# A float32 network of attention, a gated layer and eight experts on one core: a reordered opening, ranks summed by TensorE, and an earlier turn of h

## Chip, core and metric

One core of one Trainium2 chip. The time is the device time of one execution in microseconds, from launch to end; lower is better. The core's engines run their own instruction queues and meet only at semaphores: TensorE (PE; its weight loads are listed as PEld), VectorE (DVE), ScalarE (ACT), GpSimd (POOL) and SyncE (SP), which here only issues DMAs.

## The reference

```python
# attention, per image (8) and head (8): 576 queries, 72 keys = means of 8 neighbours, width 64
scores = q @ mean8(k).T / 8;  attn = softmax(scores);  a = attn @ mean8(v)
x = a, heads side by side                      # 4608 tokens x 512
x = silu(x @ w_in) @ w_out                     # 512 -> 2048 -> 512
active = x @ w_skip > 0                        # tokens that go to an expert
logits = x @ w_gate                            # 8 experts, e = argmax
out = x + active * max_prob * (relu(x @ w1[e]) @ w2[e])   # w1: 512x1024, w2: 1024x512
```

Every large product is made of three float32r products of high and low parts (`PASSES`: hi*hi, hi*lo, lo*hi). A high part is ScalarE's rounding copy, a low part the difference, taken by VectorE or, for w_in and w_out, by GpSimd.

## The kernel before, in words

Line numbers are those of the profile. There are two blocks of code, each with a queue for every engine; between them all engines meet at a barrier.

**First block, block 0 to 11 of 384 tokens, first half of the hidden layer (steps of FA=6).** The order is written out by hand for each engine. Step s = 6b+f makes twelve up-products of 384 columns (`up`, L729) into `p_h`, ScalarE's silu (L1020, L1022), the low part `low_g` (L1175) and, two steps later, nine down-products (`down`, L759). Between them stand turns of the attention for later tokens: `transpose_q` and `copy_qT`, `scores`, `shift` (maximum and difference on VectorE), `exp` (ScalarE), `invert` (VectorE), `normalise` (GpSimd, L1451), `transpose_probs` and `copy_pT`, `values`, and `high_x`, `low_x`. An image has five tiles (n, t) of queries. Its keys are folded from eight to one by three additions (`fold_keys`, VectorE, L1125 to L1130) and its values likewise on GpSimd (`fold_values`), except that the second half of image 0's values is folded on VectorE (`fold_first_values`). For later blocks the turns are in `third`; for block 0 they are in each engine's function `opening`, by turn p = 4f to 4f+3, and before it comes a straight list of calls. SP issues loads in one order, with waits of its own: `load_weight(i)` waits for the low part that frees its stage, `load_keys`/`load_values` for the fold that frees `raw`, `load_queries` for the transpose three tiles before. In block 0 weights come as 12 pieces, w_in and w_out of a chunk of hidden units in turn.

**Second half (steps of FB=10).** Blocks 0 to 11 again, the tokens' x read back from memory. While block b is made, VectorE adds the halves of y for block b-1 (`add_y`), makes 27 dot products with w_skip and w_gate (`dot`, L1269), and then `choose(b-1)` at step f=7 (logits less their maximum, argmax, a 0/1 `mask` of 3 tiles x 8 experts). At f=8 TensorE makes `rank(b-1)` (L771): the products of `mask` with a strictly triangular matrix `before` and with `ones`. `find_place` (L1306 to L1316) sums the tiles' counts one after the other into `base`, adds and masks the rank, and gives each token its row in its expert's list; GpSimd scatters the rows (L1492). For the last block the scores come from TensorE (`turn_last`, `score_last`, L791). After its find_place come `count_tiles` (15 small steps), six of expert 0's eight low parts (L259), and on SP four pads of the lists, the first load of list rows, and four pads more (L525 to L535). Weights of an expert are eight pieces of 128x1024, 0 to 3 of w1 and 4 to 7 of w2; expert 0's are loaded in the order `FIRST_ORDER` = 0, 1, 4, 2, 5, 3, 6, 7.

**Second block, the experts.** For each expert a loop over tiles of 128 listed tokens. A tile on TensorE: 12 products for half 0 of h, 12 for half 1 (L1643), in which `transpose_h(0)` (L1635) stands ahead of the ninth, `transpose_rows` of the next tile (L1624), then 24 products for y (L1654), with `transpose_h(1)` ahead of the fifth. ScalarE makes relu (L1686) and the high parts of the turned h (L1692), VectorE the low parts (L1739), the gate, `token_i` (L1752, the token's index for the store, after a wait for the store before) and, in the next tile, `result` (L1731); GpSimd stores it by an indirect DMA (L1778). Between two experts ScalarE makes high parts (L1670) and VectorE low parts (L259) of eight pieces.

Of the kernel before, what the change touches and what calls it, by code (L numbers as in the profile page):

```python
# [37 lines left out]
NR = 8  # L38
# [50 lines left out]

def value_turn(n, half):  # L90

    return 1 if n == 0 else 2 * n + half
# [37 lines left out]
def network(nc, q, k, v, w_in, w_out, w_skip, w_gate, w1, w2, out):  # L130
# [15 lines left out]
    base = mem.put("base", [P, BJ + 1, NE])  # L146
# [57 lines left out]
    mask = route_mem.put("mask", [P, BJ, NE])  # L204
# [38 lines left out]
    with ExitStack() as ctx:  # L243
# [13 lines left out]

        def take_low(e, i):
            return nc.vector.tensor_tensor(ew[e % 2][1][i][:], e_raw[i][:], ew[e % 2][0][i][:].bitcast(F32), ALU.subtract)  # L259

        with ExitStack() as banks:
# [16 lines left out]
            v_first = sem("v_first")  # L278
# [46 lines left out]
            def _(sp):  # L325
# [9 lines left out]
                def load_keys(n, half):  # L335
                    if half == 1:
                        sp.wait_ge(k_summed, 2 * n + 1)
                    elif n == 2:
                        sp.wait_ge(k_summed, 1)
                    else:  # L340
                        sp.wait_ge(v_summed, value_turn(n - 1, 1))
                    sp.dma_start(raw[:], pooled(k_v, n, half)).then_inc(raw_in, 16)

                def load_values(n, half):
                    if half == 0:
                        sp.wait_ge(k_summed, 2 * n + 2)
# [12 lines left out]
                def load_weight(i):  # L359

                    f = i // 2
# [5 lines left out]
                    if i % 2 == 0:  # L367
# [31 lines left out]
                def opening(f):  # L399

                    if f == 0:
                        load_weight(7)
                        load_keys(2, 0)
                        load_queries(1, 3)
                        load_weight(8)
                    if f == 1:
# [3 lines left out]
                        store_x(0)  # L410
                        store_x(1)
                        load_weight(11)
                    if f == 2:
                        load_queries(2, 0)
                        load_queries(2, 1)
                        load_keys(2, 1)
                        store_x(2)
                    if f == 3:
                        load_queries(2, 2)
                        load_values(2, 0)  # L420
                    if f == 4:
                        load_queries(2, 3)
                        load_values(2, 1)
# [10 lines left out]
                load_weight(0)  # L434
                load_weight(1)
                load_queries(0, 4)
                load_first(3, k_v, 1, 0)
                load_first(4, k_v, 1, 1)
# [6 lines left out]
                load_queries(1, 2)  # L445
                load_first(5, v_v, 1, 0)
                load_weight(6)
# [68 lines left out]
                for i in range(2):  # L516
                    sp.wait_ge(lo_done, i + 1)
                    load_piece(sp, 1, i)
                store_y(NB - 1)
                sp.wait_ge(ends_ready, 1)  # L520
# [17 lines left out]
            def _(pe):  # L538
                def transpose_keys(n):
                    pe.wait_ge(k_summed, 2 * n + 2)  # L540
# [52 lines left out]
                def opening(p):  # L593

                    if p in (0, 1):
                        transpose_probs(0, 3, p)
                    if p == 2:
                        transpose_probs(0, 4, 0)
                    if p == 3:
                        transpose_probs(0, 4, 1)  # L600
                        pe.wait_ge(x_lo_done, UNITS * 2)
                        transpose_keys(1)
                    if p == 4:
                        pe.wait_ge(k_blk_ready, 2)
                        transpose_q(1, 0)
                    if p == 5:
                        scores(1, 0, 0)
                        pe.wait_ge(qT_copied, NT + 1)
                        transpose_q(1, 1)
                    if p == 6:  # L610
                        scores(1, 0, 1)
                        pe.wait_ge(qT_copied, NT + 2)
                        values(2, 0)
                    if p == 7:
                        scores(1, 1, 0)
                        values(2, 1)
                    if p == 8:
                        scores(1, 1, 1)
                        pe.wait_ge(x_lo_done, UNITS * 3)
                        transpose_q(1, 2)  # L620
                    if p == 9:
                        scores(1, 2, 0)
                        pe.wait_ge(qT_copied, NT + 3)
                        transpose_q(1, 3)
                    if p == 10:
                        scores(1, 2, 1)
                    if p == 11:
                        scores(1, 3, 0)
                        pe.wait_ge(qT_copied, NT + 4)
                        transpose_q(1, 4)  # L630
                    if p == 12:
                        scores(1, 3, 1)
                    if p in (13, 14):
                        scores(1, 4, p - 13)
                        transpose_probs(1, 0, p - 13)
                    if p == 15:
                        transpose_probs(1, 1, 0)
                        pe.wait_ge(qT_copied, NT + 5)
                        transpose_keys(2)
                    if p == 16:  # L640
                        transpose_probs(1, 1, 1)
                        pe.wait_ge(k_blk_ready, 3)
                        transpose_q(2, 0)
                    if p == 17:
                        scores(2, 0, 0)
                        pe.wait_ge(qT_copied, 2 * NT + 1)
                        transpose_q(2, 1)
                    if p == 18:
                        scores(2, 0, 1)
                        pe.wait_ge(qT_copied, 2 * NT + 2)  # L650
                        values(3, 0)
                    if p == 19:
                        scores(2, 1, 0)
                    if p == 20:
                        scores(2, 1, 1)
                        values(3, 1)
                    if p == 21:
                        pe.wait_ge(x_lo_done, UNITS * 4)
                        transpose_q(2, 2)
                    if p == 22:  # L660
                        transpose_probs(1, 2, 0)
# [1146 lines left out]
```

## Time and profile before

| | us |
|---|---|
| median of 3 runs | 1427.43 |
| lowest, highest of them | 1423.52, 3377.54 |
| profiled execution, its time | 1425.02 |
| its span, first to last instruction | 1423.2 |
| TensorE busy | 1337.0 |
| VectorE busy | 741.9 |
| ScalarE busy | 503.6 |
| GpSimd busy | 232.1 |
| mean granted TensorE clock | 0.975 |

The busy times are shares of the span of one profiled execution. Times of rows are counted from the span's start. A matmul row's length holds its tail, which overlaps the next; the distance of two starts is what one takes from the engine.

### The profile page before, as it was taken

To read this page: it belongs to the slowest core of one execution; us is meant where nothing else is said; L and a number is where in the kernel's file an instruction comes from. 1 tells how busy PE (TensorE), PEld (TensorE's weight loads), DVE (VectorE), ACT (ScalarE), POOL (GpSimd) and SP (SyncE) were. 2 spreads that over 40 slices of the span, in tenths; PEclk is the share of its full clock that TensorE was granted. 3 is DMA by queue.
4 is the path that set the end of the run, shared out by engine and by line. 5 is a ranking of instruction groups with operands and counts; after the bars stand their busy time and mean duration, and the time that the engine had idled before them with its cause. 6 is when DMAs were issued, how large, how long until landed. Compare 5 with 4: busy or idle time off the path is not lost. (4 is left out here: it accounts for less than half of the span.)

```text
span 1423.2 us, 20252 instructions
## 1 busy us (share of the span) xinstructions
PE 1337.0 (94%) x7016; PEld 1149.5 (81%) x7016; DVE 741.9 (52%) x1767; ACT 503.6 (35%) x960; POOL 232.1 (16%) x210
## 2 busy tenths in 40 slices
PE   5689999999999999999999999999588999999897
PEld 4567888888888899999999999999476777777676
DVE  6565565554541135656676565676676222223743
ACT  3445454553553232121222212123274222223733
POOL 3543543412320110000000000000100000000000
PEclk9789999999999999999999999999789999999999
DMA  9626656445412382321022332121487111111721
GB/s 206 158 70 172 160 143 156 130 136 134 121 66 75 118 291 87 113 100 59 31 89 101 111 112 74 41 81 68 166 290 263 38 45 37 45 38 45 273 76 39
DMA packets 136032, 162.22 MB, mean 114 GB/s; under 512 B 45042, under 2 KB 90098, under 8 KB 135952
## 3 DMA queue, kind: packets, MB, share of 16 engines
q1 hardware_dynamic: 130832, 148.99, 34.2%
q0 software_dynamic: 5120, 12.19, 2.3%
q8 instruction: 47, 0.77, 0.2%
q14 instruction: 33, 0.27, 0.1%
HBM read 109.05 MB, written 56.98 MB: 117 GB/s over the span
## 5 line engine op out<-in xcount | busy, mean ns | idle before, releaser
L729 PE MATMUL p_h<-x_hi,win_hi 128*128 128x384 f32 x768 | 266.1, 347 | 0.0
L1175 DVE TENSOR_TENSOR g_lo<-g_full,g_hi 128x384 fp32r<-128x384 f32 x192 | 119.5, 623 | 276.9 <-ACT g_hi L1022 276.9
L729 PE MATMUL p_h<-x_hi,win_lo 128*128 128x384 f32 x768 | 260.3, 339 | 0.0
L729 PE MATMUL p_h<-x_lo,win_hi 128*128 128x384 f32 x768 | 259.4, 338 | 0.0
L1020 ACT ACTIVATE g_full<-p_h 128x384 f32<-128x384 f32 x192 | 94.0, 490 | 406.7 <-PE p_h L729 406.5
L759 PE MATMUL p_y<-wout_hi,g_hi 128*128 128x512 f32 x576 | 232.2, 403 | 0.0
L759 PE MATMUL p_y<-wout_hi,g_lo 128*128 128x512 f32 x576 | 227.5, 395 | 0.0
L759 PE MATMUL p_y<-wout_lo,g_hi 128*128 128x512 f32 x576 | 227.2, 394 | 0.0
L1654 PE MATMUL pe_y<-e,hT 128*128 128x512 f32 x672 | 173.6, 408 | 16.4 <-DVE hT L1739 16.4
L1269 DVE CUSTOM_DVE_ANT_0 product<-rows,w_score 128x512 f32<-128x512 f32 x297 | 186.8, 688 | 0.0
L1643 PE MATMUL pe_h<-e,exT 128*128 128x512 f32 x672 | 170.8, 403 | 2.0 <-DVE exT L1726 2.0
L1654 PEld LDWEIGHTS pe_y<-e,hT 128*128 128x128 f32 x672 | 124.4, 192 | 48.1 <-DVE result L1731 12.8
L729 PEld LDWEIGHTS p_h<-x_hi,win_hi 128*128 128x128 f32 x768 | 145.7, 190 | 9.1 <-issue 3.1
L1643 PEld LDWEIGHTS pe_h<-e,exT 128*128 128x128 f32 x672 | 126.2, 191 | 30.6 <-issue 2.4
L729 PEld LDWEIGHTS p_h<-x_lo,win_hi 128*128 128x128 f32 x768 | 145.6, 190 | 5.8
L729 PEld LDWEIGHTS p_h<-x_hi,win_lo 128*128 128x128 f32 x768 | 145.3, 189 | 0.0
L759 PEld LDWEIGHTS p_y<-wout_hi,g_lo 128*128 128x128 f32 x576 | 108.5, 188 | 24.0
L759 PEld LDWEIGHTS p_y<-wout_hi,g_hi 128*128 128x128 f32 x576 | 108.8, 189 | 19.6 <-issue 2.8
L759 PEld LDWEIGHTS p_y<-wout_lo,g_hi 128*128 128x128 f32 x576 | 108.7, 189 | 17.5
L1492 POOL DMA_INDIRECT lists<-rows,place_i x36 | 36.1, 1003 | 481.2 <-DVE place_i L1316 434.8
L1739 DVE TENSOR_TENSOR hT<-pe_hT,hT 128x512 fp32r<-128x512 f32 x56 | 38.7, 691 | 140.9 <-ACT hT L1692 140.9
L1022 ACT ACTIVATE g_hi<-p_h 128x384 fp32r<-128x384 f32 x192 | 93.7, 488 | 0.0
(163 smaller groups left out, 1430.9 us busy)
## 6 DMA issues: line engine op xcount, KB each, us to landing
e_raw<-in_moe_w SPq DMA_DIRECT2D x64, 512.0 KB, 5.1
xT_hi<-x_hi SPq DMA_DIRECT2D x24, 384.0 KB, 4.0
xT_lo<-x_lo SPq DMA_DIRECT2D x24, 384.0 KB, 4.7
y_half<-y_sb SPq DMA_DIRECT2D x12, 768.0 KB, 5.1
x_hi<-xT_hi SPq DMA_DIRECT2D x12, 768.0 KB, 6.2
x_lo<-xT_lo SPq DMA_DIRECT2D x12, 768.0 KB, 7.9
rows<-y_half SPq DMA_DIRECT2D x12, 768.0 KB, 4.6
out<-rows SPq DMA_DIRECT2D x12, 768.0 KB, 4.4
```

The lines of the kernel that those rows point to most:

```text
L729: last = nc.tensor.matmul(p_h[s % 2][:, 0:BT], win[pw][:, slot, ch * P:(ch + 1) * P], x[px][:, ch, cols], start=ch == 0 and i == 0, stop=c ...
L759: last = nc.tensor.matmul(p_y[:, j, :], g[s % G_RING][pg][:, j * P:(j + 1) * P], wout[pw][:, slot_of(f), :], start=f == first_f and i == 0 ...
L1020: nc.scalar.activation(g_full[s % 2][:], p_h[s % 2][:, 0:BT], ACT.Silu)
L1022: nc.scalar.activation(g[s % G_RING][0][:], p_h[s % 2][:, 0:BT], ACT.Silu).then_inc(g_hi_done, 1)
L1175: nc.vector.tensor_tensor(g[s % G_RING][1][:], g_full[s % 2][:], g[s % G_RING][0][:].bitcast(F32), ALU.subtract).then_inc(g_lo_done, 1)
L1269: nc.vector.tensor_tensor_reduce(out=product[:, i % 2, :], in0=rows[b % 2][:, j, 0:DM], in1=w_score[:, n, :], scale=1.0, scalar=0.0, op0=A ...
L1492: nc.gpsimd.indirect_dma_start(out=lists[:, :], out_offset=bass.IndirectOffsetOnAxis(place_i[:, j:j + 1], 0), in_=rows[b % 2][:, j, :], in ...
L1643: last = nc.tensor.matmul(p_h[:, half, :], exT[px][:, ch, :], w1_p(e, pw, ch, half), start=n == 0, stop=n == 3 * DC - 1)
L1654: last = nc.tensor.matmul(p_y[:], hT[ph][:, f, :], w2_p(e, pw, f), start=half == 0 and n == 0, stop=half == 1 and n == 11)
L1739: nc.vector.tensor_tensor(hT[1][:, half * 4:half * 4 + 4, :], p_hT[:, half], hT[0][:, half * 4:half * 4 + 4, :].bitcast(F32), ALU.subtract ...
```

## The change

All parts come together.

1. The opening's order, on all five queues. Pieces of weights come as w_in 0, w_in 1, w_out 0, w_out 1, then in turn. Half 0 of image 1's keys is folded by GpSimd (`fold_second_keys`, after low_weight(1)) and half 1 by VectorE ahead of low_x(0,0); before, VectorE folded both in turns 0 and 1. The transposes of probabilities (0,3) move from turns 0 and 1 to 6 and 7, those of (0,4) from 2 and 3 to 12 and 13, the keys of image 1 from 3 to 1, the queries (1,0) from 4 to 0.
2. `rank` makes one product with `before` over four tiles of the mask (the fourth zero) and adds six of `ones` with one tile's mask, 8 columns each, so that every tile's rank and the total come out of TensorE. `base` is one tile wide, and `find_place` is four steps and an update. `choose` has its mask earlier.
3. Seven of expert 0's eight low parts come before the last choose (three inside the last block's steps 7 to 9), and seven pieces of expert 1 are loaded before the barrier instead of two; ScalarE makes four high parts of it and VectorE two low parts there.
4. `transpose_h(0)` stands ahead of the sixth product of half 1, not the ninth.
5. `token_i` is copied in `take_result`, ahead of the wait for y; `e_kept` is cleared by GpSimd.

TensorE, ahead of and in block 0 (turns 16 to 23 likewise two to four turns later than before, images 1 and 2):

```diff
 def opening(p):
-    if p in (0, 1):
-        transpose_probs(0, 3, p)
-    if p == 2:
-        transpose_probs(0, 4, 0)
-    if p == 3:
-        transpose_probs(0, 4, 1)
+    if p == 0:
         pe.wait_ge(x_lo_done, UNITS * 2)
+        transpose_q(1, 0)
+    if p == 1:
+        pe.wait_ge(qT_copied, NT + 1)
         transpose_keys(1)
     if p == 4:
         pe.wait_ge(k_blk_ready, 2)
-        transpose_q(1, 0)
+        transpose_q(1, 1)
+        scores(1, 0, 0)
     if p == 5:
-        scores(1, 0, 0)
...
         scores(1, 0, 1)
+    if p in (6, 7):
+        transpose_probs(0, 3, p - 6)
...
+    if p in (12, 13):
+        scores(1, 3, p - 12)
+        transpose_probs(0, 4, p - 12)
...
+    if p in (14, 15):
+        scores(1, 4, p - 14)
+        if p == 14:
+            pe.wait_ge(qT_copied, NT + 5)
+        values(2, p - 14)
```

GpSimd:

```diff
 normalise(0, 1)
+normalise(0, 2)
 low_weight(0)
-normalise(0, 2)
-for i in range(1, 4):
-    low_weight(i)
-normalise(0, 3)
-normalise(0, 4)
+low_weight(1)
+fold_second_keys()
+low_weight(2)
+low_weight(3)
 def opening(f):
     if f == 0:
+        normalise(0, 3)
         low_weight(4)
         low_weight(5)
     if f == 1:
         low_weight(6)
         low_weight(7)
+    if f == 2:
         fold_values(1, 0)
-    if f == 2:
         low_weight(8)
         low_weight(9)
+        normalise(0, 4)
+    if f == 3:
         normalise(1, 0)
         normalise(1, 1)
-        fold_values(1, 1)
-    if f == 3:
         low_weight(10)
         low_weight(11)
+        fold_values(1, 1)
...
```

VectorE, ahead of block 0, then ScalarE:

```diff
 fold_first_values()
-shift(0, 3, 0)
+fold_keys(1, 1)
 low_x(0, 0)
 low_x(0, 1)
-shift(0, 3, 1)
+shift(0, 3, 0)
 low_x(1, 0)
 low_x(1, 1)
+shift(0, 3, 1)
 shift(0, 4, 0)
 shift(0, 4, 1)
-invert(0, 3)
-invert(0, 4)
...
-high_weight(1)
-exp(0, 3)
-exp(0, 4)
 high_weight(2)
 high_weight(3)
+exp(0, 3)
```

SP, block 0 (queries (2,3), (2,4) now ahead of load_values(2,1)):

```diff
     if f == 4:
+        store_x(2)
+        load_values(2, 0)
+    if f == 5:
         load_queries(2, 3)
-        load_values(2, 1)
         load_queries(2, 4)
...
+    if b == 1 and f == 0:
+        load_values(2, 1)
```

Ranks, places, experts:

```diff
 def rank(b):
...
-    for i, lhsT in enumerate((before, ones)):
-        last = nc.tensor.matmul(p_t[:, i * BJ * NE:(i + 1) * BJ * NE], lhsT[:],
-                                mask[:].rearrange("p j e -> p (j e)"), start=True, stop=True)
+    nc.tensor.matmul(p_t[:, 0:(BJ + 1) * NE], before[:], mask[:].rearrange("p j e -> p (j e)"), start=True, stop=False)
+    for j in range(BJ):
+        for i in range(j + 1, BJ + 1):
+            last = nc.tensor.matmul(p_t[:, i * NE:(i + 1) * NE], ones[:], mask[:, j, :], start=False,
+                                    stop=j == BJ - 1)
 def find_place(b):
...
-    step(nc.vector.tensor_copy(base[:, 0, :], base[:, BJ, :]))
-    for j in range(BJ):
-        step(nc.vector.tensor_tensor(base[:, j + 1, :], tile_sum[:, j, :], base[:, j, :], ALU.add))
+    step(nc.vector.tensor_tensor(route[:], rank, base[:].unsqueeze(1).to_broadcast([P, BJ, NE]), ALU.add))
+    step(nc.vector.tensor_tensor(route[:], route[:], mask[:, 0:BJ, :], ALU.mult))
+    step(nc.vector.tensor_reduce(place[:], route[:], AX.X, ALU.add))
+    nc.vector.tensor_tensor(place_i[:], place[:], active[:], ALU.add).then_inc(place_ready, 1)
+    step(nc.vector.tensor_tensor(base[:], p_t[:, BJ * NE:(BJ + 1) * NE], base[:], ALU.add))
...
-            if half == 1 and n == 2 * DC:
+            if half == 1 and n == DC + 1:
                 transpose_h(0)
...
 def take_result(i):
+    sent.wait(dve, i)
+    nc.vector.tensor_copy(token_i[:], e_kept[:, bass.ds((i + 2) % 2, 1), C_TOKEN:C_TOKEN + 1].rearrange("p a n -> p (a n)"))
     y_ready.wait(dve, i + 1)
```

## Rows read from the trace of the kernel before

**Rows 1.** The page: TensorE's total, and its busy tenths in 40 slices.

```profile
PE 1337.0 (94%) x7016; PEld 1149.5 (81%) x7016; DVE 741.9 (52%) x1767; ACT 503.6 (35%) x960; POOL 232.1 (16%) x210
...
PE   5689999999999999999999999999588999999897
```

**Rows 2.** Windows: start:end, length, busy time of each engine, clock, DMA share, GB/s.

```profile
33.30:104.00 70.70, 50.88 (x274) 42.65 (x274) 45.48 (x75) 33.09 (x59) 33.19 (x24) 0.81 0.47 122
...
642.00:684.00 42.00, 42.00 (x214) 38.11 (x214) 26.96 (x88) 8.73 (x20) 2.92 (x3) 1.00 0.21 76
```

**Rows 3.** Timeline of TensorE, opening: start us, us, what, idle before it and releaser.

```profile
33.31 0.41 PE L729 MATMUL p_h<-x_hi,win_hi 128*128 128x384 f32 x1
...
41.46 1.07 PE L573 MATMUL p_t<-ident,probs 128*72 128x128 f32 x4 [6.87 <-POOL probs L1451]
...
60.54 0.45 PE L729 MATMUL p_h<-x_hi,win_hi 128*128 128x384 f32 x1
...
86.02 0.71 PE L542 MATMUL p_x<-ident,k_sum 72*128 72x72 f32 x4 [3.49 <-DVE k_sum L1130]
...
103.98 0.34 PE L729 MATMUL p_h<-x_hi,win_hi 128*128 128x384 f32 x1
...
116.10 1.12 PE L550 MATMUL p_x<-ident,q_rows 128*128 128x128 f32 x4 [2.48 <-DMA q_rows<-in_q]
```

**Rows 4.** Timeline of VectorE, folds of keys in the opening.

```profile
38.28 2.12 DVE L1125 TENSOR_TENSOR raw_first<-raw_first 72x1024 f32<-72x1024 f32 x1
...
43.17 1.21 DVE L1125 TENSOR_TENSOR raw_first<-raw_first 72x1024 f32<-72x1024 f32 x1
...
82.61 3.27 DVE L1130 TENSOR_TENSOR k_sum<-raw 72x256 f32<-72x256 f32 x1
```

**Rows 5.** Timeline of TensorE: two ranks, and the last scores between them.

```profile
997.86 0.29 PE L771 MATMUL p_t<-mask,before 128*128 128x24 f32 x2
998.00 0.38 PE L771 MATMUL p_t<-mask,ones 128*128 128x24 f32 x2
...
1010.86 1.91 PE L791 MATMUL p_h<-w_last,product 128*128 128x9 f32 x16
...
1015.17 0.62 PE L771 MATMUL p_t<-mask,before 128*128 128x24 f32 x2 [2.40 <-DVE mask L1298]
```

**Rows 6.** Timelines of VectorE and SP's queue, the change-over.

```profile
1016.26 0.17 DVE L1306 COPY base<-base 128x8 f32<-128x8 f32 x1 [1.14 <-PE p_t L771]
...
1018.18 0.17 DVE L1316 CAST place_i<-place 128x3 uint32<-128x3 f32 x1
...
1023.09 6.90 DVE L259 TENSOR_TENSOR e<-e_raw,e 128x1024 fp32r<-128x1024 f32 x6
...
1026.76 3.67 SPq L525 DMA_DIRECT2D lists<-pad_row  x4
```

**Rows 7.** Timelines of ScalarE and TensorE, one steady tile of the experts.

```profile
1307.23 0.60 ACT L1686 ACTIVATE h_act<-pe_h 128x512 f32<-128x512 f32 x1 [6.24 <-PE pe_h L1643]
...
1308.90 0.60 PE L1635 MATMUL pe_hT<-ident,h_act 128*128 128x128 f32 x4
...
1310.26 0.60 PE L1624 MATMUL pe_xT<-ident,e_rows 128*128 128x128 f32 x4
1311.09 1.17 PE L1654 MATMUL pe_y<-e,hT 128*128 128x512 f32 x4 [0.22 <-DVE hT L1739]
```

**Rows 8.** Timelines of TensorE and VectorE, first tiles; last, line 1654's waits in all.

```profile
1044.17 1.17 PE L1654 MATMUL pe_y<-e,hT 128*128 128x512 f32 x4 [0.22 <-DVE hT L1739]
...
1058.60 1.16 PE L1654 MATMUL pe_y<-e,hT 128*128 128x512 f32 x4 [1.42 <-DVE hT L1739]
...
1074.95 2.04 PE L1654 MATMUL pe_y<-e,hT 128*128 128x512 f32 x4 [3.17 <-DVE hT L1739]
...
1064.01 0.15 DVE L1752 CAST token_i<-e_kept 128x1 uint32 x1 [1.99 <-POOLq L1782]
...
  DVE hT L1739: 16.4, 28
```

More of the change, by code:

```diff
@@ L515, in _ @@
                 store_y(NB - 2)
-                for i in range(2):
+                for i in range(4):
                     sp.wait_ge(lo_done, i + 1)
-                    load_piece(sp, 1, i)
+                    load_piece(sp, 1, FIRST_ORDER[i])
                 store_y(NB - 1)
+                for i in range(4, 7):
+                    sp.wait_ge(lo_done, i + 1)
+                    load_piece(sp, 1, FIRST_ORDER[i])
                 sp.wait_ge(ends_ready, 1)
@@ L1070, in _ @@
                             silu(step_a(b, f))
+                            opening(4 * f + 2)
                             if f < 4:
@@ L1110, in _ @@
                     nc.scalar.activation(yT[j], p_yT[j], ACT.Copy).then_inc(yT_copied, 1)
+                act.wait_ge(h_ready, LAST + 1)
+                for i in W1_PIECES:
+                    take_high(act, 1, i)
             @block.vector
@@ L1193, in opening @@
[L1193 to L1205 removed]
+                        invert(0, 3)
@@ new lines, in opening @@
+                    if p in (4, 5):
+                        shift(1, 0, p - 4)
+                    if p in (8, 9):
+                        shift(1, 1, p - 8)
+                    if p in (10, 11):
+                        shift(1, 2, p - 10)
+                    if p == 11:
+                        invert(0, 4)
+                        fold_keys(2, 0)
+                    if p in (12, 13):
+                        shift(1, 3, p - 12)
+                        invert(1, p - 12)
+                    if p in (14, 15):
+                        shift(1, 4, p - 14)
+                        low_x(2, p - 14)
@@ L1206, in opening @@
+                    if p == 16:
+                        fold_keys(2, 1)
+                    if p in (19, 20):
+                        shift(2, 0, p - 19)
+                    if p in (20, 21):
+                        low_x(3, p - 20)
+                    if p == 20:
+                        invert(1, 2)
+                    if p == 22:
+                        invert(1, 3)
+                    if p == 23:
                         shift(2, 1, 0)
-                        invert(1, 2)
-                    if p == 20:
+                        invert(1, 4)
@@ L1413, in _ @@
                             find_place(b - 1)
-                for i in range(2):
+                        if b == NB - 1 and f >= 7:
+                            first_low(FIRST_ORDER[f - 7])
+                for i in FIRST_ORDER[3:5]:
                     first_low(i)
                 add_y(NB - 1)
+                for i in FIRST_ORDER[5:7]:
+                    first_low(i)
                 choose(NB - 1)
@@ L1419, in _ @@
                 count_tiles()
-                for i in range(2, NR):
-                    first_low(i)
+                first_low(FIRST_ORDER[7])
+                for i in range(2):
+                    dve.wait_ge(hi_done, i + 1)
+                    take_low(1, i).then_inc(lo_done, 1)
             @block.gpsimd
@@ L1535, in _ @@
                             continue
+                        if b == 1 and f == 0:
+                            fold_values(2, 1)
                         if tau < THIRDS and p0 == 0:
```

293 lines of the change are left out of this document (131 added, 162 removed).

## The prediction, made before the changed kernel ran

> **What bounds the kernel now.** I read the profiled execution from the outside in. The page comes first: TensorE is busy 94% of the span, and in its row of 40 slices only the first four, two in the middle (1031 to 1090 us) and the last are clearly below 9 [rows 1]. So a change can win only where those gaps are, and any instruction added to TensorE elsewhere costs its full length. Second, the windows: from 33.3 to 104.0 us TensorE is busy 50.9 of 70.7 us at a mean clock of 0.81, while a block of the second half (642 to 684) shows 42.00 of 42.00 us at clock 1.00 [rows 2]. Third, the timeline of TensorE in the opening: the first up-product starts at 33.31, then the engine waits 6.87 us for normalised probabilities from GpSimd, later 3.49 us for a key sum and, after block 0 has ended at 103.98, 2.48 us for a query load [rows 3]. Fourth, the change-over from the network's first part to the experts, and last a tile of the experts, where each of 28 tiles has a wait for VectorE [rows 6 to 8].
>
> **Part 1, the opening (33 to 160 us).** The order is changed on all five queues; no arithmetic goes or comes. I went through it wait by wait with the durations of before.
> First the loss. The keys of image 1 are now folded before block 0: half 1 on VectorE ahead of low_x(0,0), half 0 on GpSimd after low_weight(1). A fold beside a working GpSimd took 4.9 us (38.28 to 43.17), where its first step took 2.12 us, against 1.21 us for the same step at 43.17, beside an idle GpSimd; the worst single step was a 72x256 add of 3.27 us [rows 4]. VectorE reaches the fold at 28.2 us, so it ends between 33 and 36; I take 34.5. Behind it, at 0.5 us for a low_x and 0.9 for a shift, stand two low_x, shift(0,3,0), two low_x and shift(0,3,1), some 4.1 us, and the first up-product waits for the last of these: 38.7 instead of 33.3, 5.4 us lost (bounds 4.0 and 6.8).
> Then the gain. Directly behind it, TensorE had waited 6.9 us for normalise(0,3), which GpSimd did after three weight pieces [rows 3, 4]; now that transpose stands at turn 6, and query transposes and keys of image 1, already there, take its place. By my walk step 1 starts near 43.7, step 2 at 50.4 (before 60.5), step 3 at 57.1. In step 3 a new wait appears: normalise(0,4) stands on GpSimd behind fold_values(1,0) and weight pieces 8 and 9, whose high parts ScalarE makes only after three exponentials; ready near 64, so TensorE waits some 5 us and falls to its low clock. Behind that wait are queued scores(1,3,1), down(1) and all later turns. Step 4 starts near 73.4, step 5 at 81.5 and block 1 at 92.8 (before 104.0): 11 us earlier [rows 3]. The fold of keys (2,1), which had cost 3.49 us at 86.02, costs under 1 us, as its load is issued behind fold_keys(2,0) at about 64. On SP's queue load_values(2,1) now stands behind queries (2,3) and (2,4), so the wait of 2.48 us at 116.10 with the slow products after it (1 us) goes: 3.5 us [rows 3]. Sum: -14.5 us. Bounds: -4, if GpSimd is late at each of its new turns by one fold of 4.9 us, and -22, if VectorE's first fold ends at 33 and step 3's wait isn't there.
> Here a rule speaks against the change. The Trainium skill, "SBUF — State Buffer", section "SBUF: two separate sides", says that a VectorE operation with two SBUF inputs and a GpSimd operation that reads SBUF exclude each other for a whole instruction. The trace agrees as far as it shows 2.12 against 1.21 us [rows 4]. By the rule alone both folds of image 1 would run one after the other, and the first product would be at the late end, 40.1 us.
>
> **Part 2, ranks summed by TensorE.** rank(b) grows from 2 to 7 products. A product of two f32 operands shows as 2 matmul rows (x2 for one line of code), so 4 become 14: 10 more, each of 8 columns with a weight load of its own. The nearest row is score_last's group of 16, with 9 columns: from 1010.86, 1.91 us with a tail of 0.26, 0.11 us apart [rows 5]. In the present rank the first pair is 0.14 us, 0.07 each (997.86 to 998.00). I take 0.11, as those too load weights each time: 1.1 us in a rank. Eleven of the twelve stand in blocks where TensorE has no idle time [rows 2], so nothing hides them: +12.1 us (bounds +7.7 at 0.07 and +13.2 at 0.12). What VectorE saves there (four short steps a block) is off the path.
> The Trainium skill, "TensorE: Matmul & The Clock Gate", section "Back-to-back issue gap", gives an isolated product of up to 64 columns about 25 ns. By it the eleven ranks would cost 2.8 us; the 0.11 us of the row speaks against it.
>
> **Part 3, the change-over (1000 to 1034 us).** Choose(11) reaches the mask with two steps fewer before it and one unwaited: 0.5 us earlier. The rank is at the low clock part of the time, where a pair lasts 0.62 us against 0.29 at 997.86, so 10 more cost about 2 us [rows 5]. Find_place then needs 0.64 us from first step to place_i, against 1.92 (1016.26 to 1018.18) [rows 6]. Together -0.5 +2.0 -1.3 = +0.2, within the step sizes nothing, bounds -0.7 and +1. VectorE's block shortens by three of six low parts (6.90 us for six, so 3.5) [rows 6], but that is hidden: SP issues four pads from 1026.76 for 3.67 us, to 1030.43, after the scatters and the row load, and the block's end waits for it. The gain is only behind the barrier: ScalarE no longer makes two high parts ahead of exT although TensorE's transposes were ready some 0.45 us before. I take -0.6 with a little from tile 0. If the pads weren't the last, 3 us more would come off.
>
> **Part 4, h's first half turned at the fifth product.** In a steady tile ScalarE's relu of half 0 runs from 1307.23 to 1307.83, but TensorE turns it at 1308.90, after eight products of half 1; the turned and split half is there at 1311.09, while TensorE's row transposes from 1310.26 take 0.36 us and are over at 1310.62: 0.47 us lost [rows 7]. Three products (0.70 us) earlier is 1308.20, still 0.3 us after the relu, and the half is ready at 1310.4, before it is needed. Late next is half 1's split, 0.1 to 0.2 us ahead of its use. The waits for hT sum to 16.4 us in 28 tiles; the long ones (1.42, 3.17, 1.42, 1.43, 3.34, 0.71) make 11.5, and 4.9 us are 22 tiles at 0.22 [rows 8]; the first of these is tile 0. So 21 x 0.47 = -9.9 us (bounds 0, if another wait takes over, and -10.3).
>
> **Part 5, the token's copy.** It moves from the tile's end, where VectorE waited for the previous store (1.99 us at 1064.01, and as much once more near the end) before it split the next weights, to just before the result [rows 8]. Six tiles are bound by eight low parts. The first intervals are 14.43 (1044.17 to 1058.60), 16.35 (to 1074.95) and 15.72 us, the later three 14.43, 16.53 and 16.06 us: 93.5 [rows 8]. Without the store's wait, and the low clock that follows it (2.04 instead of 1.16 us for four products), each can be 14.43 plus the copy, which is now in the chain: 0.15 to 0.6 us, taken as 0.35. 6 x 14.78 = 88.7: -4.8 us (bounds -6.0 and 0).
>
> **Sum.** 1425.0 (the profiled execution; span 1423.2 and 1.8 around it) -14.5 +12.1 -0.6 -9.9 -4.8 = 1407.3, 1.2% less; against the median of the runs, 1427.4, 1.4% less.
>
> **Rivals.**
> A. The opening's wait only moves: GpSimd and VectorE block each other at each fold, and block 1 starts at 101 or later. For it: 4.9 and 3.27 us [rows 4]. Against: GpSimd idles long between its turns. The opening gives 4: 1417.8.
> B. The small products are nearly free, by overlap or the skill's rule: +2.8 instead of +12.1, 1398.0. Against: 0.11 us a piece [rows 5].
> C. The opening gives its whole bound, as the slow clock goes too (0.81 [rows 2]): 1399.8.
> D. Slower: the summing products serialise. Six of the seven add into the same few columns; if each must wait for the one before to drain, it costs its full duration of about 0.27 us rather than 0.11: 14 x 0.27 - 0.45 = 3.3 us a rank, 11 ranks 36.6: 1431.8. It decides from 2.7 us a rank (29.8 us of gains over 11). Against it: the up-products add into one bank and overlap fully.
> E. The turn doesn't pay, since half 1's split comes late by what the first half won: -9.9 becomes 0, 1417.2.
>
> **How the numbers follow.** Forecast 0.52, A 0.13, B 0.10, C 0.10, D 0.05, E 0.10. A change of 2% is about what a measurement of this kernel can tell from none; the line is at 1398.9 us. B and C lie about on it, so half of each counts, and the low tail of the forecast with it: faster 0.20. D and a little of A and E together with the rank's upper bound: slower 0.06. Same: 0.74. The range runs from 1393 (B or C with the token's bound) to 1421 (A and E with the rank's bound); the forecast's own is 1400 to 1414.
>
> **What would show it.** First up-product near 38.7; block 1 near 93; a wait at the transpose of probabilities (0,4) near 58 to 64; ranks of 14 matmul rows lasting 1.5 us, and 1.1 us more from one to the next; the last pad issued at about 1030; steady tiles 0.47 us closer together; no wait of VectorE before token_i. The forecast is wrong if ranks stay under 0.8 us or over 2 us, or if block 1 starts after 98.

## The result, and the profile after

The changed kernel takes 1416.65 us (median of 5 runs, 1414.56 to 1417.43), beside 1425.17 us for the kernel before on the same chip: ratio 0.9942, 95% interval 0.993 to 0.9954. It is 8.5 us faster; 1407.3 was forecast, some 18 us less than before. Half of the gain is missing, though the time lies within the range. The profiled execution has a span of 1414.3 us, 8.9 less than that of before, so its trace can be used to find the half.

The page, first TensorE's total and its 40 slices (compare [rows 1]):

```profile
PE 1342.0 (95%) x7136; PEld 1160.1 (82%) x7136; DVE 727.3 (51%) x1717; ACT 503.3 (36%) x960; POOL 238.9 (17%) x214
...
PE   4779999999999999999999999999958999999997
```

The same stretch as in [rows 2], by windows:

```profile
33.30:104.00 70.70, 53.56 (x294) 44.52 (x295) 41.27 (x77) 34.85 (x61) 37.21 (x28) 0.84 0.44 116
```

120 matmul rows more, as forecast, and the last slices fuller. But the opening, from which most was to come, is busy 53.6 instead of 50.9 us, at a clock of 0.84 instead of 0.81: hardly another picture. TensorE's timeline in it (compare [rows 3]):

```profile
39.89 0.66 PE L747 MATMUL p_h<-x_hi,win_hi 128*128 128x384 f32 x1 [0.82 <-issue]
...
51.59 0.42 PE L747 MATMUL p_h<-x_hi,win_hi 128*128 128x384 f32 x1
...
66.62 1.07 PE L598 MATMUL p_t<-ident,probs 128*72 128x128 f32 x4 [5.79 <-POOL probs L1483]
...
84.34 0.44 PE L567 MATMUL p_x<-ident,k_sum 72*128 72x72 f32 x4 [3.47 <-DVE k_sum L1152]
...
93.05 0.87 PE L614 MATMUL p_x<-probsT,v_sum 72*64 72x192 f32 x8 [0.87 <-issue]
...
102.47 1.30 PE L589 MATMUL p_s<-k_blk,qT 128*128 128x144 f32 x4 [1.95 <-DVE probs L1174]
103.39 0.69 PE L747 MATMUL p_h<-x_hi,win_hi 128*128 128x384 f32 x1
```

Step 2 is 9 us earlier than before (51.59 against 60.54), block 1 only 0.6 us (103.39 against 103.98). What the first steps won was given back in waits further on. VectorE's folds of keys show why (compare [rows 4]); the first of them stands ahead of the first up-product:

```profile
27.94 2.28 DVE L1147 TENSOR_TENSOR raw_first<-raw_first 72x1024 f32<-72x1024 f32 x1
30.26 2.71 DVE L1149 TENSOR_TENSOR raw_first<-raw_first 72x512 f32<-72x512 f32 x1
33.00 1.37 DVE L1152 TENSOR_TENSOR k_sum<-raw_first 72x256 f32<-72x256 f32 x1
...
78.74 2.92 DVE L1147 TENSOR_TENSOR raw<-raw 72x1024 f32<-72x1024 f32 x1
81.70 1.63 DVE L1149 TENSOR_TENSOR raw<-raw 72x512 f32<-72x512 f32 x1
83.36 0.83 DVE L1152 TENSOR_TENSOR k_sum<-raw 72x256 f32<-72x256 f32 x1
```

and GpSimd's timeline beside the second of them:

```profile
65.25 1.32 POOL L1483 TENSOR_TENSOR probs<-probs,inv 128x576 f32<-128x576 f32 x1
67.60 1.15 POOL L1483 TENSOR_TENSOR probs<-probs,inv 128x576 f32<-128x576 f32 x1 [1.03 <-DVE inv L1186]
73.60 1.15 POOL L1483 TENSOR_TENSOR probs<-probs,inv 128x576 f32<-128x576 f32 x1 [4.85 <-DVE inv L1186]
...
78.20 2.38 POOL L1461 TENSOR_TENSOR raw_first<-raw_first 72x1024 f32<-72x1024 f32 x1
80.66 2.12 POOL L1463 TENSOR_TENSOR raw_first<-raw_first 72x512 f32<-72x512 f32 x1
```

The other places are as the forecast had them. TensorE's timeline around a rank of fourteen rows shows 1.65 us from the last product ahead of it to the first behind it (656.64 to 658.29); in the kernel before such a stretch is 0.53 us (659.45 to 659.98).

```profile
656.64 0.34 PE L747 MATMUL p_h<-x_hi,win_lo 128*128 128x384 f32 x1
656.81 0.30 PE L788 MATMUL p_t<-mask,before 128*128 128x32 f32 x2
656.95 1.48 PE L791 MATMUL p_t<-mask,ones 128*128 128x8 f32 x12
658.29 0.47 PE L777 MATMUL p_y<-wout_hi,g_hi 128*128 128x512 f32 x1
```

The timelines at the change-over (TensorE's last rank, VectorE's place_i, SP's pads; compare [rows 5, 6]) and of two steady tiles and one with new weights (compare [rows 7, 8]):

```profile
1022.54 0.63 PE L788 MATMUL p_t<-mask,before 128*128 128x32 f32 x2 [1.86 <-DVE mask L1316]
1022.99 2.71 PE L791 MATMUL p_t<-mask,ones 128*128 128x8 f32 x12
...
1026.44 0.16 DVE L1330 TENSOR_TENSOR place_i<-place,active 128x3 uint32<-128x3 f32 x1
...
1035.46 3.98 SPq L548 DMA_DIRECT2D lists<-pad_row  x4
...
1294.86 1.18 PE L1693 MATMUL pe_y<-e,hT 128*128 128x512 f32 x4
1307.34 1.18 PE L1693 MATMUL pe_y<-e,hT 128*128 128x512 f32 x4
1321.84 1.17 PE L1693 MATMUL pe_y<-e,hT 128*128 128x512 f32 x4 [0.79 <-DVE hT L1774]
```

and the waits of line 1693 for hT in all, us and times:

```profile
  DVE hT L1774: 4.7, 6
```

The steady tiles are 12.48 us apart and wait for nothing on this line; only the six tiles with new weights still do.

A ledger by stages, made from such rows of both traces. "Opening" ends at the first rank (575.06, now 569.94); "ranks" goes from there to the last (440.11, now 452.60 us); the change-over from the last rank to tile 0's first pe_y (29.00, now 29.01); the experts from there to the end of the span (379.0, now 362.75).

| term | forecast | in the traces |
|---|---|---|
| opening | -14.5 | -5.1 |
| eleven ranks | +12.1 | +12.5 |
| change-over and tile 0 | -0.6 | 0.0 |
| experts: turn of h, token | -9.9 - 4.8 | -16.3 |
| sum | -17.7 | -8.9 |

### The profile page after: what moved, and what is told of

Its sections match the earlier page's. It is cut to its first block and busy times, and to the rows that moved or that the text cites. A ratio compares the mean times of both kernels' runs of the same rounds, so it can differ in the third digit from the quotient of the medians.

```text
span 1414.3 us, 20482 instructions
## 1 busy us (share of the span) xinstructions
PE 1342.0 (95%) x7136; PEld 1160.1 (82%) x7136; DVE 727.3 (51%) x1717; ACT 503.3 (36%) x960; POOL 238.9 (17%) x214
## 5 line engine op out<-in xcount | busy, mean ns | idle before, releaser
L1693 PE MATMUL pe_y<-e,hT 128*128 128x512 f32 x672 | 170.1, 402 | 4.7 <-DVE hT L1774 4.7
L747 PEld LDWEIGHTS p_h<-x_hi,win_hi 128*128 128x128 f32 x768 | 145.6, 190 | 10.1 <-issue 4.2
```

The costliest lines, as they stand in the source:

```text
L747: last = nc.tensor.matmul(p_h[s % 2][:, 0:BT], win[pw][:, slot, ch * P:(ch + 1) * P], x[px][:, ch, cols], start=ch == 0 and i == 0, stop=c ...
L1693: last = nc.tensor.matmul(p_y[:], hT[ph][:, f, :], w2_p(e, pw, f), start=half == 0 and n == 0, stop=half == 1 and n == 11)
```

## The experiments

My theory after the traces: in block 0 TensorE always waits for VectorE or GpSimd, at one turn after the other, and each wait has a small local cause of its own (the order on one queue, or two folds side by side). The rival: the engines' total work, or the clock, bounds block 0, and a wait that is removed comes back at the next turn. The first four kernels undo one part each (1, 2, 4 and 5), to see that the ledger holds; the next four each remove one wait; the last four ask what a small product costs and whether the gains add. The kernel before took 1424.07 us beside the first four, 1425.15 beside the next four and 1423.91 beside the last; each ratio is to that. Part 3 of the change, the earlier low parts and weight loads, has no kernel of its own.

**The opening undone.** The diff's parts for the opening are taken back on all five queues, the rest stays:

```
-    pe.wait_ge(k_summed, key_turn(n, 1))
-    if n == 1:
-        pe.wait_ge(k_first, 3)
+    pe.wait_ge(k_summed, 2 * n + 2)
...
-    if p in (6, 7):
-        transpose_probs(0, 3, p - 6)
+    if p in (0, 1):
+        transpose_probs(0, 3, p)
...
```

> The changed kernel with the opening's order of before on all five queues, and all else as changed. Theory (the opening gave only the 5.1 us that the two traces show between their first ranks, 575.06 and 569.94): 1416.7 + 5.1 = 1421.8 us, first rank near 575.1, block 1 from 104.0. By the forecast's term (14.5 us) it would be 1431. Rival: the new order of loads and folds also costs time behind block 1, so that undoing it costs less than 4 us.

Measured: 1420.0 us, ratio 0.9965 (0.995 to 0.9979); first rank at 574.9. So the opening is worth 3.3 us by the ratios (0.9965 against 0.9942), 4.3 us by the spans and 4.9 at the first rank. The 14.5 of the forecast are excluded. The rival's number, under 4 us, is met by the ratios, but not its mechanism: from block 1's start to the first rank this kernel needs 470.1 us (from 104.77), the changed one 466.6, so the new order gains behind block 1.

**The rank undone.**

```
-    nc.tensor.matmul(p_t[:, 0:(BJ + 1) * NE], before[:], mask[:]..., start=True, stop=False)
-    for j in range(BJ):
-        for i in range(j + 1, BJ + 1):
-            last = nc.tensor.matmul(p_t[:, i * NE:(i + 1) * NE], ones[:], mask[:, j, :], ...)
+    for i, lhsT in enumerate((before, ones)):
+        last = nc.tensor.matmul(p_t[:, i * BJ * NE:(i + 1) * BJ * NE], lhsT[:], mask[:, 0:BJ, :]...)
...
+    for j in range(BJ):
+        step(nc.vector.tensor_tensor(base[:, j + 1, :], tile_sum[:, j, :], base[:, j, :], ALU.add))
```

> The changed kernel with the rank of before: two products, the running base built by VectorE. Theory (each rank pays its ten further matmul rows in full, 43.43 against 42.28 us from one rank to the next): 11 x 1.15 = 12.7 us less, and some 0.3 back at the change-over, so 1404 to 1405 us, pitch of a block 42.3 us. Rival (part of the 1.15 us is VectorE's new waits, or lies beside other work): pitch stays over 42.8 us and the time over 1409.

Measured: 1399.72 us, ratio 0.9831 (0.9812 to 0.9849): by the ratios 15.8 us less than the changed kernel, by the spans 17.0, where 12 to 13 were expected. The trace splits the 17.0. From the first rank to the last it is 12.7 us shorter, as expected. From there to the end it is 2.3 us shorter and not 0.3 longer: from the mask's start (1007.62) to place_i (1010.52) are 2.90 us, with four more dependent steps, against 4.14 us (1022.30 to 1026.44) with the long rank at the low clock. Ahead of the first rank it is 1.9 us shorter, though nothing was changed there. The same wait stands at the end of block 0, but what follows it differs. Windows over it, of the changed kernel:

```profile
100.00:104.00 4.00, 2.05 (x11) 1.84 (x10) 3.45 (x10) 0.60 (x1) 3.56 (x4) 0.77 0.22 38
104.00:108.00 4.00, 4.00 (x25) 3.94 (x24) 1.00 (x3) 0.59 (x1) 0.65 (x1) 0.80 0.85 245
```

and of this one:

```profile
100.00:104.00 4.00, 2.05 (x14) 1.94 (x13) 3.67 (x10) 0.60 (x1) 3.55 (x4) 1.00 0.26 36
104.00:108.00 4.00, 4.00 (x27) 3.60 (x26) 1.17 (x3) 1.96 (x4) 0.79 (x2) 1.00 0.91 272
```

with its timeline of TensorE:

```profile
102.10 0.73 PE L589 MATMUL p_s<-k_blk,qT 128*128 128x144 f32 x4 [1.95 <-DVE probs L1172]
102.57 0.44 PE L747 MATMUL p_h<-x_hi,win_hi 128*128 128x384 f32 x1
```

The wait is 1.95 us in both. In the changed kernel the products behind it run at the lower of TensorE's two clock levels (1.2 GHz) until 105.5: four scores take 1.30 us and the first up-product 0.69. Here they take 0.73 and 0.44. From the start of those scores to the first rank are 467.5 or 467.6 us in four kernels where they took 1.23 to 1.30 (the changed kernel, the token's copy undone, and two below), and 465.9 to 466.0 in four with the same wait where they took 0.73 (this one, the turn of h undone, and two below). So 1.5 us of a difference between two of these kernels can be that, and the rank's own worth is 14 to 15 us. No edit is needed for such a difference. The ten executions of the kernel below with the turn of h undone fall into two groups: three take 1425.12 to 1425.49 us at a mean granted clock of 0.982, seven take 1426.51 to 1427.55 us at 0.979. That it is this wait at which the two groups part is not shown: each kernel has one profile.

**The turn of h undone.**

```
-    if half == 1 and n == DC + 1:
+    if half == 1 and n == 2 * DC:
```

> The changed kernel with h's first half turned after the eighth product of half 1, as before. Theory (the early turn gives 0.49 us in each of the tiles that TensorE bounds): 17 x 0.49 = 8.3 us and up to four tiles more at the start and end, so 1425 to 1427 us, steady tile 12.97 us. Rival (the wait moves to half 1's split): under 3 us more, under 1420.

Measured: 1426.64 us, ratio 1.0015 (1.0006 to 1.0025): 10.4 us more by the ratios. Steady tiles are 12.93 us apart instead of 12.48; the wait for hT is back in every tile (28 times, 13.6 us). Without this one-line part the change as a whole is no gain.

**The token's copy undone.**

```
-    sent.wait(dve, i)
-    nc.vector.tensor_copy(token_i[:], e_kept[:, bass.ds((i + 2) % 2, 1), ...])
...
+    sent.wait(dve, i)
+    nc.vector.tensor_copy(token_i[:], e_kept[:, bass.ds(i % 2, 1), ...]).then_inc(g_chain, 1)
+    dve.wait_ge(g_chain, 4 * i + 4)
```

> The changed kernel with the token's copy back at the end of a tile, where it waits for the previous store. Theory: the tiles with new weights take 14.4, 16.4 and 15.8 us again twice, that is some 4 to 5 us more in six tiles, 1421 us. Rival (the early turn alone removed the low clock behind that wait, and the copy is worth nothing): within 1 us of 1416.7.

Measured: 1421.7 us, ratio 0.9976 (0.9966 to 0.9987): 4.8 us more by the ratios. The first tiles are 14.44, 15.93 and 15.53 us apart, against 14.50, 14.66 and 14.49. The rival is out.

**One wait less, first: GpSimd's order.**

```
     fold_values(1, 0)
+    normalise(0, 4)
     low_weight(8)
     low_weight(9)
-    normalise(0, 4)
```

> The changed kernel with GpSimd's normalise(0,4) ahead of weight pieces 8 and 9 instead of behind them. Theory (in block 0 TensorE waits where GpSimd or VectorE comes late to its turn, and what is taken from one wait is kept): inv is there at 61.4 us, so the probabilities are normalised at 62.7 instead of 66.6; TensorE's wait of 5.79 us falls to about 2, block 1 starts near 99.6, 1413 us. Rival (the waits behind it, for the key sum and for VectorE's shifts, take over what is won): block 1 at 102.5 or later, over 1415.5.

Measured: 1413.22 us, ratio 0.992 (0.9904 to 0.9937). TensorE's timeline:

```profile
63.95 0.63 PE L598 MATMUL p_t<-ident,probs 128*72 128x128 f32 x4 [2.72 <-POOL probs L1483]
...
81.20 0.45 PE L567 MATMUL p_x<-ident,k_sum 72*128 72x72 f32 x4 [3.52 <-DVE k_sum L1152]
```

3.07 us come off at this wait, the next is as long as it was (3.52), and the last wait of block 0 ends at 99.32 instead of 102.47. What is won is kept.

**Second: two folds apart.**

```
     normalise(1, 0)
+    fold_values(1, 1)
     normalise(1, 1)
     low_weight(10)
     low_weight(11)
-    fold_values(1, 1)
```

> The changed kernel with GpSimd's fold_values(1,1) moved into its idle time of 4.85 us between normalise(1,0) and normalise(1,1), so that VectorE's fold_keys(2,1) has no fold of GpSimd beside it. Theory (the two folds slow each other): its first step takes 1.2 instead of 2.92 us and the fold 3 instead of 5.4 us, TensorE's wait of 3.47 us for the key sum falls to about 1, 1414 us. Rival (VectorE's fold is long by itself, or the sums that the skill's rule of exclusion bars move elsewhere): the step stays over 2.5 us and the time within 1 us of 1416.7.

Measured: 1411.44 us, ratio 0.9909 (0.9892 to 0.9925). VectorE's fold of keys (2,1), now with GpSimd idle beside it, and TensorE's wait for it:

```profile
78.46 1.21 DVE L1147 TENSOR_TENSOR raw<-raw 72x1024 f32<-72x1024 f32 x1
79.70 0.69 DVE L1149 TENSOR_TENSOR raw<-raw 72x512 f32<-72x512 f32 x1
80.42 0.42 DVE L1152 TENSOR_TENSOR k_sum<-raw 72x256 f32<-72x256 f32 x1
...
80.99 0.44 PE L567 MATMUL p_x<-ident,k_sum 72*128 72x72 f32 x4 [0.40 <-DVE k_sum L1152]
```

2.4 us instead of 5.4 for the same three adds, a wait of 0.40 instead of 3.47, and the last wait of block 0 ends at 97.56, 4.9 earlier. GpSimd's fold itself went unslowed too in its new place (1.28 instead of 2.12 us for its second add). This is the clearest run of the study: nothing was changed on VectorE or TensorE.

The gain is larger than the wait. From the transposes of the key sum to the end of block 0's last wait are 16.57 us here and 18.13 in the changed kernel, 1.6 less. Windows over the stretch behind the wait, of the changed kernel and of this one, show why: the long wait was followed by the low clock, the short one isn't.

```profile
84.00:88.00 4.00, 3.66 (x16) 2.97 (x17) 0.75 (x2) 1.75 (x5) 0.00 (x0) 0.64 0.51 136
```

```profile
80.00:84.00 4.00, 3.60 (x25) 2.99 (x24) 1.37 (x3) 2.94 (x7) 0.00 (x0) 1.00 0.81 250
```

**Third: the first fold later.**

```
-    fold_keys(1, 1)
     low_x(0, 0)
...
     shift(0, 4, 1)
+    fold_keys(1, 1)
```

> The changed kernel with VectorE's fold_keys(1,1) behind shift(0,4,1) instead of ahead of low_x(0,0). Theory (the fold of 6.4 us ahead of the first up-product is the whole of its delay): first up-product at 33.5 to 34.5 instead of 39.9, the key sum ready near 38 to 40 as GpSimd's own fold of keys is done by then, and TensorE waits 1 us or less for it; block 1 about 5 us earlier, 1411.5 us. Rival (the wait moves to the transposes of image 1's keys, as the fold lies beside GpSimd's work again): a wait of over 3 us there, over 1414.5.

Measured: 1410.97 us, ratio 0.9902 (0.9886 to 0.9919). TensorE's timeline:

```profile
34.09 0.41 PE L747 MATMUL p_h<-x_hi,win_hi 128*128 128x384 f32 x1 [1.37 <-DVE probs L1174]
39.31 0.69 PE L567 MATMUL p_x<-ident,k_sum 72*128 72x72 f32 x4 [2.44 <-issue]
```

The first up-product is 5.8 us earlier, near the 33.31 of [rows 3]. Ahead of the key transposes TensorE now stands still for 2.44 us, more than expected. The rival's mechanism is there, short of its 3 us: VectorE's fold starts at 35.62, and its first add takes 2.41 us instead of 1.21 beside GpSimd's low parts of two weight pieces (34.41 to 36.95). Of the 5.8 us 4.5 remain at the last wait of block 0 (97.94).

**Fourth: shifts ahead of inverts.**

```
-    if p == 22:
-        invert(1, 3)
     if p == 23:
         shift(2, 1, 0)
-        invert(1, 4)
         shift(2, 1, 1)
+        invert(1, 3)
+        invert(1, 4)
```

> The changed kernel with both shifts of (2,1) ahead of invert(1,3) and invert(1,4) on VectorE at the end of block 0. Theory: the wait of 1.95 us at 102.47 falls to about 0.5, block 1 starts 1.4 us earlier, 1415.3 us. Rival (the inverts come late instead, GpSimd's normalise(1,3) and (1,4) with them, and a wait of the same size stands in block 1): block 1 earlier and the first rank not, 1416.7.

Measured: 1412.93 us, ratio 0.992 (0.9903 to 0.9936). The wait of 1.95 us is one of 0.70, now for ScalarE's qT, and ends at 101.49; no wait replaces it in block 1, and the low clock behind it is gone (1.00 in 100:104). Both together are the 2.4 us by which the first rank is earlier (567.5). The rival is out.

**The price of a small product, by fewer products.** The sums are the same:

```
     for j in range(BJ):
-        for i in range(j + 1, BJ + 1):
-            last = nc.tensor.matmul(p_t[:, i * NE:(i + 1) * NE], ones[:], mask[:, j, :], ...)
+        last = nc.tensor.matmul(p_t[:, (j + 1) * NE:(BJ + 1) * NE], ones[:],
+                                mask[:, j, :].unsqueeze(1).to_broadcast([P, BJ - j, NE]), ...)
```

> The changed kernel with four products in a rank instead of seven: the mask of tile j goes through one product whose right operand is read three, two and one times over. The sums and their columns (up to 24 a product) are the same. Theory (the price is one of matmul rows, each with its own weight load: 10 rows more cost 1.15 us, 0.115 us a row): 8 rows instead of 14, 0.69 us less a rank, 11 x 0.69 = 7.6 us, and 1.2 us at the low clock of the last rank, so 1408 us and a pitch of 42.75 us. Rival (the price is that products add into the same columns one after the other, or that of columns): pitch over 43.2 us, 1414 us or more.

Measured: 1407.73 us, ratio 0.9877 (0.9859 to 0.9896). The stretch around a rank is 0.98 us instead of 1.65 (656.55 to 657.53), 0.67 less, as six rows at 0.115 make it. The price of these f32 products is per matmul row; columns (24 or 8) don't matter, nor does adding into the same ones, which each product here does right behind the one before.

**The same, by type.**

```
-    ones = route_mem.put("ones", [P, P])
-    before = route_mem.put("before", [P, P])
+    ones = route_mem.put("ones", [P, P], BF16)
+    before = route_mem.put("before", [P, P], BF16)
...
-    mask = route_mem.put("mask", [P, BJ + 1, NE])
+    mask = route_mem.put("mask", [P, BJ + 1, NE], BF16)
```

> The changed kernel with mask, ones and before in bf16 (they hold only 0 and 1), so that each of the seven products is one matmul row instead of two; all else the same. Theory (0.115 us a row): 7 rows less, 0.8 us less a rank, 8.9 us in eleven, and 1.3 us at the last rank, 1406.5 us and a pitch of 42.6 us. Rival (each product has a fixed price, whatever its rows): pitch over 43.2 us and 1414 us or more.

Measured: 1399.58 us, ratio 0.9824 (0.9807 to 0.9842). Both sides of the expectation were too dear. TensorE's timeline:

```profile
652.39 0.34 PE L748 MATMUL p_h<-x_hi,win_lo 128*128 128x384 f32 x1
652.57 0.19 PE L789 MATMUL p_t<-mask,before 128*128 128x32 bf16 x1
652.61 0.29 PE L792 MATMUL p_t<-mask,ones 128*128 128x8 bf16 x6
652.76 0.48 PE L778 MATMUL p_y<-wout_hi,g_hi 128*128 128x512 f32 x1
```

Seven bf16 products take 0.37 us from the product ahead to the one behind, less than the two f32 products of before (0.53). Six follow each other in 0.15 us, 0.025 us each, against 0.11 us for each of two f32 rows.

**All four moves, and the old rank.** (The four diffs above and that of the rank.)

> The changed kernel with the rank of before and all four moves in the opening: normalise(0,4) ahead of weight pieces 8 and 9, fold_values(1,1) in GpSimd's idle time, fold_keys(1,1) behind shift(0,4,1), both shifts of (2,1) ahead of the inverts. Theory (the waits stand one behind the other, so their gains add): ratio 0.9831 - 0.0022 - 0.0033 - 0.0040 - 0.0022 = 0.9714, 1384 us, block 1 from about 87 to 89, first rank near 554. Rival (with the waits shortened another engine, ScalarE's table loads or the transfers, bounds block 0): block 1 after 92 and over 1389 us.

Measured: 1388.88 us, ratio 0.9751 (0.9733 to 0.9769), 5.3 us more than expected by the ratio. Block 1 starts at 91.20, between the two expectations. Beside the kernel with the old rank alone the four moves give 11.4 us by the ratios and 11.3 at the first rank (568.0 and 556.7), not 16.7. Alone they had brought the end of block 0's last wait forward by 3.15 + 4.9 + 4.5 + 1.0 = 13.6 us. The 3.1 us between 16.7 and 13.6 are about twice the 1.5 us of the low clock behind that wait: the profiles of the first fold's and of the shifts' move are without it, that of the changed kernel is with it, so it was counted as won twice, and the old rank's kernel was without it already. Of the 2.2 us between 13.6 and 11.4, 1.3 have a place. VectorE's timeline there:

```profile
62.71 0.74 DVE L1179 TENSOR_REDUCE total<-probs 128x8 f32<-128x576 f32 x1
63.49 1.56 DVE L1181 TENSOR_SCALAR total<-total 128x8 f32<-128x8 f32 x1
65.08 0.20 DVE L1184 RECIPROCAL inv<-total 128x8 f32<-128x8 f32 x1
65.20 1.58 DVE L1195 TENSOR_TENSOR g_lo<-g_full,g_hi 128x384 fp32r<-128x384 f32 x1
```

and GpSimd's, in the same stretch:

```profile
62.65 2.36 POOL L1461 TENSOR_TENSOR raw_first<-raw_first 72x1024 f32<-72x1024 f32 x1
65.09 1.28 POOL L1463 TENSOR_TENSOR raw_first<-raw_first 72x512 f32<-72x512 f32 x1
```

The fold that was moved out of the way of one fold now lies beside two short operations: one of 0.17 us takes 1.56, one of 0.56 takes 1.58, and TensorE waits 1.96 us at 67.79 for a shift behind them (0.67 us at that turn in the changed kernel). The rival had a part of the truth: a removed wait can come back, but as a new collision of a fold with VectorE's work; that the work fills block 0 isn't seen here.

**The same with the mask in bf16.**

> As the kernel with all four moves and the rank of before, and mask, ones and before in bf16 as well: two rows a rank instead of four. Theory: 2 x 0.115 us x 12 = 2.8 us less than that kernel, 1381.5 us. Rival (a pair of long products overlaps its second rows already): within 1 us of it.

Measured: 1384.22 us, ratio 0.9721 (0.97 to 0.9742): 4.7 us less than the kernel without bf16, more than the 2.8 expected, for the same reason as above: 0.24 instead of 0.53 us around a rank make 3.1 us from the first rank to the last, and behind the last rank it is 1.1 us shorter. It beats both kernels of this case, by 2.8% the one before.

## Why the prediction was wrong, by its steps

**The opening, -14.5 forecast, -5.1 in the trace: the step that failed.** Its beginning held: first up-product at 39.89 (38.7 forecast), step 2 at 51.59 (50.4), step 3 at 58.72 (57.1), the wait for normalise(0,4) 5.79 us (5) ending at 66.62 (64). Then step 4 came at 77.63 (73.4), step 5 at 90.05 (81.5) and block 1 at 103.39 (92.8), a shortfall of 10.6 us. The pieces by the trace:
- The fold of keys (2,1) was to cost under 1 us, as its load is issued behind fold_keys(2,0). The load was in time; the fold was not, because GpSimd's fold_values(1,1) had been put beside it. TensorE waited 3.47 us, of which 3.07 went when the two were set apart, and 1.6 us of the low clock behind the wait went with them. I had used this very effect for the first fold and not asked, for the later ones, which fold of GpSimd the new order puts beside them.
- The walk had no wait at turn 23, though the diff shows an invert ahead of each shift there: 1.95 us, and at the low clock behind it the first up-product comes 0.92 us after the scores instead of 0.47.
- The waits under 1 us (0.60, 0.77, 0.67, 0.87) weren't in the walk at all. The first two lie ahead of 66.62 and are within the next piece; the other two are 1.5 us.
- First up-product and normalise(0,4) later than I took them: 1.2 and 2.6 us at their ends, the first part of the second. The fold itself ended at 34.37, where I had 34.5; what came late was behind it, where VectorE waited 0.94 and 0.72 us for ScalarE's high parts of x. So the other value that the forecast had set, 40.1 us for folds which run one after the other, is near the 39.89 by luck: in it the fold ends at 36.

Added up: 2.5 + 1.6 + 1.95 + 0.45 + 1.5 + 2.6 is the 10.6 us. The part behind block 1 was sized at 3.5 us and gave 4.5; it is nearly all of the 5.1. Rival A named the result, block 1 at 101 or later and 1417.8 us, and had 0.13. The mechanism it gives (a block at each fold) was right for the fold of keys (2,1), and in part at the block's end, where VectorE's low part of g at 98.80 takes 1.30 instead of 0.56 us beside a fold of GpSimd; the rest of the loss was queue order, short waits and the clock.

**Ranks, +12.1 forecast, +12.5 in the trace.** Right, and in the mechanism: the row of the last scores gave 0.11 us a row, the runs with fewer rows 0.11. Rivals B and D are out: the stretch grew by 1.12 us. The Trainium skill, "TensorE: Matmul & The Clock Gate", section "Back-to-back issue gap", gives about 25 ns for an isolated product of up to 64 columns. The bf16 rows of the experiment agree with it (0.025 us); the f32 rows measured 0.11 us, over four times that.

**Change-over, -0.6 forecast, 0.0 in the trace.** The last rank at the low clock cost 2.71 us for its twelve ones-rows alone, and place_i comes 5.72 us after the score copy, 5.37 before; 0.2 us were forecast. The terms were small and cancelled. With the old rank the same stretch is 26.70 us (1007.86 to 1034.56), so the rest of the change gave 2.3 us there, more than forecast, and the long rank took all of it back. The cover was read rightly: SP's pads stayed the last at the barrier, and VectorE, done earlier, idled.

**Turn of h and token, -14.7 forecast, -16.3 in the trace.** 17 steady tiles by 0.49 us (12.97 to 12.48) and the last four by 0.44 are 10.1; six tiles with new weights went from 93.5 to 87.3 us, 6.2, as the copy cost less in the chain than the 0.35 us I took. Undoing each alone gave back 10.4 and 4.8. Rival E is out. Half 1's split, which the forecast named as late next, never was: the 0.79 us at 1321.84 are a wait for half 0's split (VectorE, 1321.02 to 1321.70), in a tile where VectorE comes late from the new weights.

**The range.** Its upper end, 1421, is said to be rivals A and E with the rank's bound. By their own terms A and E together give 1407.3 + 10.5 + 9.9 = 1427.7, so the end was set too low; the time lies inside it all the same.

## What to carry to other kernels

When a reordering takes a wait away, walk each engine's new queue to the end, and write beside every long operation of VectorE what GpSimd does in that same time: both kinds of step that failed here stood in the diff. Price each remaining wait of the walk, the short ones too, and the low clock that can follow it. Small sums of 0/1 masks on TensorE belong in bf16: seven such products cost less than two in f32.

## What the runs showed of the hardware that was not expected

- Some operations of VectorE wait for the end of a GpSimd instruction that began before them, however short their own work is. In the kernel with all four moves an operation on 128x8 values starts at 63.49 and ends at 65.05, beside a GpSimd add from 62.65 to 65.01: 1.56 instead of 0.17 us. The reduction just ahead of it, 0.74 us at 62.71 beside the same add, was not held up: in the changed kernel it takes 0.74 us at 94.95 too, with GpSimd idle. In the changed kernel the first step of fold_keys(2,1) starts at 78.74 and ends at 81.66, which is the end of GpSimd's step (80.58) and 1.1 us, nearly the step's own 1.21. The Trainium skill, "SBUF — State Buffer", section "SBUF: two separate sides", describes such a lock, held for a whole instruction, for VectorE operations with two SBUF inputs and for those in a two-port mode; the trace agrees with the lock. The operation of 1.56 us has one input; whether it ran in a two-port mode the trace doesn't show.
- A 128-column weight load of bf16 shows as 96 ns, of f32 as 192 ns, and small products follow each other every 0.025 and 0.11 us a row: the ratio is over four where the loads' ratio is two. Why isn't settled here.
- Behind the same wait of 1.95 us, with the same work around it, the granted clock over 100 to 104 us was 0.77 in one kernel's profile and 1.00 in another's; it moves a time by 1.5 us, where the single moves in the opening were worth 3 to 6 us each.
